# Attention operands loaded in their final layout, and half of the probability copies moved to ScalarE

### What is the reference?

```python
k_sum = k.reshape(B, H, nb, block, D).max(axis=3)        # 24 blocks of 32 keys
v_sum = v.reshape(B, H, nb, block, D).mean(axis=3)
scores_l = scale * np.matmul(q, k.transpose(0, 1, 3, 2))
mask_l = np.abs(pos[:, None] - pos[None, :]) < window    # window of 16
scores_s = scale * np.einsum('bhsd,bhnd->bhsn', q, k_sum) + np.log(block)
scores_all = np.concatenate([np.where(mask_l, scores_l, -1e9), scores_s], axis=-1)
a = np.exp(scores_all - scores_all.max(axis=-1, keepdims=True))
a = a / (np.sum(a, axis=-1, keepdims=True) + 1e-09)
return np.matmul(a, np.concatenate([v, v_sum], axis=2))
```

### What does the change do?

The host hands over keys with features in rows (two heads to 128 rows), queries with features in rows and zeros where the other head lies, and values already cut into overlapping windows with the column of ones. Each is one transfer a pair, with two buffers each. The transposes, their copies and the queries' scale factor are gone; the scale now sits in the mask step on VectorE. ScalarE copies the turned probabilities of tiles 0, 2 and 4 of each pair, one tile later in its own order, VectorE those of 1, 3 and 5.

```diff
-    put("mask", -mask)
+    put("mask", mask / SCALE)
...
+        kT = a(2 * KTW).rearrange("p (b s) -> p b s", b=2)
...
-            def load_qk(i):
-                for raw, dram, signal in ((k_raw, k_dram, k_in), (q_raw, q_dram, q_in)):
-                    for hh in range(2):
-                        sp.dma_start(raw[:, :, hh, :], dram[bass.ds(2 * i + hh, 1)].rearrange("a p t d -> p (a t) d")).then_inc(signal, 16)
+            def load_k(i, par):
+                sp.dma_start(kT[:, par, PRE:PRE + S], k[i]).then_inc(k_in[par], 16)
+
+            def load_q(i, par):
+                sp.dma_start(qT[:, par].rearrange("p u h q -> p (u h q)"), q[i]).then_inc(q_in[par], 16)
 
             def load_v(i, par):
-                for hh in range(2):
-                    vh = v_dram[bass.ds(2 * i + hh, 1)].rearrange("a s d -> (a s) d")
-                    early, late = vW[NB:NB + HQ, par, :, hh, 0:D], vW[NB + HQ:KW, par, :, hh, 0:D]
-                    sp.dma_start(early[PRE:HQ, 0], vh[0:FIRST, :]).then_inc(v_in[par], 16)
-                    rest = vh[FIRST:FIRST + (UNITS - 1) * HQ, :].rearrange("(u p) d -> p u d", p=HQ)
-                    sp.dma_start(early[:, 1:UNITS], rest).then_inc(v_in[par], 16)
-                    sp.dma_start(late[:, 0:UNITS - 1], rest[0:WK - HQ]).then_inc(v_in[par], 16)
-                    lo = FIRST + HQ * (UNITS - 1)
-                    sp.dma_start(late[0:S - lo, UNITS - 1], vh[lo:S, :]).then_inc(v_in[par], 16)
+                sp.dma_start(vW[NB:KW, par].rearrange("p u h e -> p (u h e)"), v_win[i]).then_inc(v_in[par], 16)
...
-            load_qk(0)
+            load_k(0, 0)
+            load_q(0, 0)
             sp.dma_start(cst[:, P:late], consts[:, P:late]).then_inc(consts_in, 16)
             sp.wait_ge(v_cleared, 2)
             sp.wait_ge(blocks_set, 1)
             load_blocks(0, 0)
             load_v(0, 0)
+            load_k(1, 1)
             load_blocks(1, 1)
+            load_q(1, 1)
             def next_pair(i, par, more=True, constants=False):
 
-                sp.wait_ge(qk_ps, 3 * (i + 1))
-                load_qk(i + 1)
+                sp.wait_ge(av_ps, ST * i + SIX)
+                load_v(i + 1, 1 - par)
                 if more:
                     sp.wait_ge(vsum_ok, i + 1)
                     load_blocks(i + 2, par)
+                    sp.wait_ge(kwin_ok, i + 1)
+                    sp.wait_ge(kmax_ok, i + 1)
+                    load_k(i + 2, par)
                 if constants:
                     sp.dma_start(cst[:, late:], consts[:, late:]).then_inc(tables_in, 16)
-                sp.wait_ge(av_ps, ST * i + SIX)
-                load_v(i + 1, 1 - par)
+                if more:
+                    sp.wait_ge(s_ps, ST * (i + 1))
+                    load_q(i + 2, par)
...
-            def windows(i, par):
+            def windows(i, par, first=False):
 
                 half = UNITS // 2
-                early = kT[:, 0:S].rearrange("p (u n) -> p u n", u=UNITS)
-                late = kT[:, HQ:].rearrange("p (u n) -> p u n", u=UNITS)[:, :, 0:WK - HQ]
-                pool.wait_ge(qk_sb, 3 * i + 1)
+                early = kT[:, par, 0:S].rearrange("p (u n) -> p u n", u=UNITS)
+                late = kT[:, par, HQ:].rearrange("p (u n) -> p u n", u=UNITS)[:, :, 0:WK - HQ]
+                pool.wait_ge(k_in[par], 16 * ((i + 2) // 2))
+                if not first:
+                    pool.wait_ge(masked_ok, ST * (i - 1) + THREE)
                 pool.sem_inc(waited, 1)
                 pool.tensor_copy(k_win[:, par, 0:half, NB:NB + HQ], early[:, 0:half])
-                pool.wait_ge(qk_sb, 3 * i + 2)
-                pool.sem_inc(waited, 1)
                 pool.tensor_copy(k_win[:, par, half:UNITS, NB:NB + HQ], early[:, half:UNITS])
                 pool.tensor_copy(k_win[:, par, :, NB + HQ:KW], late).then_inc(kwin_ok, 1)
...
-            def stage(i, par, piece):
-
-                act.wait_ge(qk_ps, 3 * i + piece + 1)
-                if piece == 0:
-                    act.activation(kT[:, PRE:PRE + 512], Q_BANK[:, :], ACT.Copy).then_inc(qk_sb, 1)
-                    return
-                lo, n, at = (0, 256, 256) if piece == 1 else (256, 512, 0)
-                if piece == 1:
-                    act.activation(kT[:, PRE + 512:PRE + S], Q_BANK[:, 0:256], ACT.Copy)
-                for hh in range(2):
-                    r = slice(D * hh, D * hh + D)
-                    queries = Q_BANK[r, at:at + n].rearrange("p (u q) -> p u q", q=HQ)
-                    last = act.activation(qT[r, par, lo // HQ:(lo + n) // HQ, hh, :], queries, ACT.Copy, scale=-SCALE)
-                last.then_inc(qk_sb, 1)
...
+            def probs_out(i, t):
+
+                u = ST * i + t
+                act.wait_ge(pT_sb, u + TWO)
+                act.wait_ge(pT_ps, u + 1 + THREE)
+                act.wait_ge(av_ps, u + SIX - 1)
+                act.activation(pT[0:KG, t % 2].rearrange("p a h q -> p (a h q)"), T_BANK[t % 2][0:KG, 0:2 * P], ACT.Copy).then_inc(pT_sb, 1)
...
-                    if 1 <= t < 4 and not last_pair:
-                        stage(i + 1, 1 - par, t - 1)
+                    if t % 2 == 1:
+                        probs_out(i, t - 1)
...
-                                                    scale=1.0, scalar=3.0e38, op0=ALU.add, op1=ALU.min, accum_out=neg_max[:, slot + a:slot + a + 1])
+                                                    scale=-SCALE, scalar=3.0e38, op0=ALU.add, op1=ALU.min, accum_out=neg_max[:, slot + a:slot + a + 1])
...
+                dve.wait_ge(pT_sb, u + TWO)
                 dve.wait_ge(pT_ps, u + 1 + THREE)
                 dve.wait_ge(av_ps, u + SIX - 1)
                 dve.tensor_copy(pT[0:KG, t % 2].rearrange("p a h q -> p (a h q)"), T_BANK[t % 2][0:KG, 0:2 * P]).then_inc(pT_sb, 1)
...
-                    probs_out(i, t)
+                    if t % 2 == 1:
+                        probs_out(i, t)
...
-            def stage(i, par, piece):
-                def turn(raw, t, at):
-                    return pe.transpose(Q_BANK[:, at:at + P], raw[:, t].rearrange("p h d -> p (h d)"), ident)
-
-                if piece == 0:
-                    pe.wait_ge(k_in, 32 * (i + 1))
-                    for t in range(4):
-                        last = turn(k_raw, t, P * t)
-                elif piece == 1:
-                    pe.wait_ge(q_in, 32 * (i + 1))
-                    pe.wait_ge(qk_sb, 3 * i + 1)
-                    for t in range(2):
-                        turn(k_raw, 4 + t, P * t)
-                        last = turn(q_raw, t, 256 + P * t)
-                elif piece == 2:
-                    pe.wait_ge(qk_sb, 3 * i + 2)
-                    for t in range(4):
-                        last = turn(q_raw, 2 + t, P * t)
-                last.then_inc(qk_ps, 1)
...
-                    pe.wait_ge(qk_sb, 3 * i + 3)
+                    pe.wait_ge(q_in[par], 16 * ((i + 2) // 2))
...
-                    if t < 3 and not last_pair:
-                        stage(i + 1, 1 - par, t)
...
+    arrays["in_k"] = np.ascontiguousarray(arrays["in_k"].reshape(PAIRS, 2, S, D).transpose(0, 1, 3, 2)).reshape(PAIRS, 2 * D, S)
+    queries = np.zeros((PAIRS, 2, D, UNITS, 2, HQ), np.float32)
+    for hh in range(2):
+        queries[:, hh, :, :, hh] = arrays["in_q"].reshape(PAIRS, 2, UNITS, HQ, D)[:, hh].transpose(0, 3, 1, 2)
+    arrays["in_q"] = queries.reshape(PAIRS, P, UNITS * 2 * HQ)
+    values = np.zeros((PAIRS, 2, PRE + S + HQ, DV), np.float32)
+    values[..., D] = 1.0
+    values[:, :, PRE:PRE + S, 0:D] = arrays["in_v"].reshape(PAIRS, 2, S, D)
+    rows = HQ * np.arange(UNITS)[None, :] + np.arange(WK)[:, None]
+    arrays["v_win"] = np.ascontiguousarray(values[:, :, rows].transpose(0, 2, 3, 1, 4)).reshape(PAIRS, WK, UNITS * 2 * DV)
```

More of the change, by code:

```diff
@@ L168, in with_gates, with build @@
     return np.ascontiguousarray(np.concatenate([consts[:, :lo], gates, consts[:, hi:]], 1))
-def build(nc, q, k, v, w1, w2, ch1, ch2, consts, four, out):
+def build(nc, q, k, v, w1, w2, ch1, ch2, v_win, consts, four, out):
     cols = shape_constants()[0]
@@ L216, in build @@
         a = Cut(arena)
-        q_raw, k_raw = (a(ST * P).rearrange("p (t h d) -> p t h d", t=ST, h=2) for _ in range(2))
         qT = a(4 * S).rearrange("p (b u h q) -> p b u h q", b=2, u=UNITS, h=2)
-        kT = a(KTW)
         k_win = a(2 * UNITS * KW).rearrange("p (b u n) -> p b u n", b=2, u=UNITS)
@@ L346, in pair_of @@
             return [sem(f"{name}{i}") for i in range(n)]
-        ident_in, consts_in, tables_in, cleared, v_cleared, k_in, q_in = sems("ident_in consts_in tables_in cleared v_cleared k_in q_in")
-        v_in = pair_of("v_in")
-        qk_ps, qk_sb, kmax_ok, ksum_ok, kwin_ok, halved, vsum_ok, vmean_ok = sems("qk_ps qk_sb kmax_ok ksum_ok kwin_ok halved vsum_ok vmean_ok")
+        ident_in, consts_in, tables_in, cleared, v_cleared = sems("ident_in consts_in tables_in cleared v_cleared")
+        k_in, q_in, v_in = pair_of("k_in"), pair_of("q_in"), pair_of("v_in")
```

(41 more changed lines are left out.)

### What does the profiler show before the change?

How to read it: one execution, slowest core, us unless ns; L and a number is a source line. 1 busy time by engine, 2 the same in 40 slices (tenths; PEclk the granted TensorE clock), 3 DMA queues, 4 the chain that set the end, 5 groups by cost and what they waited for, 6 DMA issues and landing times.

```text
span 594.2 us, 10243 instructions
## 1 busy us (share of the span) xinstructions
PE 566.6 (95%) x3096; PEld 466.6 (79%) x3097; DVE 333.0 (56%) x931; ACT 241.8 (41%) x456; POOL 122.5 (21%) x135
## 2 busy tenths in 40 slices
PE   3799998999999999999999999999999999999997
PEld 2677977878878888888668888888888888888886
DVE  3878689668872684532677745554533434533333
ACT  3578766545322472321227333334333333332331
POOL 5666645303710001000100422004100000200000
PEclk9999999869999999999999999999999999999999
DMA  8979843893556553821125500000100000100001
GB/s 155 186 157 197 165 94 111 298 376 117 206 185 242 178 177 104 302 99 35 58 85 213 213 1 0 1 0 1 71 2 0 2 1 0 72 0 1 0 1 71
DMA packets 62103, 61.98 MB, mean 104 GB/s; under 512 B 45488, under 2 KB 45744, under 8 KB 61040
## 3 DMA queue, kind: packets, MB, share of 16 engines
q1 hardware_dynamic: 57328, 47.79, 28.7%
q0 software_dynamic: 3440, 11.32, 5.0%
q10 hardware_dynamic: 1296, 2.38, 1.3%
HBM read 48.58 MB, written 12.89 MB: 103 GB/s over the span
## 4 chain that ended last, share of the span: by engine, by line
PE 87%; DVE 6%; issue 2%; ACT 2%; DMA 2%; DVEq 0%; SPq 0%; ACTq 0%; POOL 0%; POOLq 0%
PE bank L2197 22%; PE bank L2184 22%; PE bank L1988 12%; PE bank L2015 11%; PE bank L1849 3%; PE bank L1822 2%; PE bank L1892 2%; PE bank L1874 2%; PE bank L1858 2%; PE bank L2000 1%; PE bank L1884 1%; PE bank L1976 1%; PE bank L2135 1%; DVE parts L1499 1%; PE bank L2091 1%
## 5 line engine op out<-in xcount | busy, mean ns | idle before, releaser
L2184 PE MATMUL bank<-parts 128*128 128x512 f32 x576 | 139.7, 392 | 0.4 <-DVE parts L1499 0.4
L2197 PE MATMUL bank<-parts 128*128 128x512 f32 x576 | 138.2, 389 | 0.0
L2197 PEld LDWEIGHTS bank<-parts 128*128 128x128 f32 x576 | 108.2, 188 | 22.4
L2184 PEld LDWEIGHTS bank<-parts 128*128 128x128 f32 x576 | 107.4, 188 | 22.7 <-issue 0.6
L1499 DVE TENSOR_TENSOR parts<-arena,parts 128x512 fp32r<-128x512 f32 (+1 forms) x108 | 78.2, 755 | 76.8 <-ACT parts L953 75.1
L1988 PE MATMUL bank<-parts 128*128 128x512 f32 x312 | 77.8, 406 | 1.1 <-DVE parts L1499 1.1
L2015 PE MATMUL bank<-parts 128*128 128x512 f32 x312 | 77.0, 398 | 0.8 <-DVE parts L1499 0.8
L1988 PEld LDWEIGHTS bank<-parts 128*128 128x128 f32 x312 | 59.6, 195 | 13.7 <-issue 1.6
L2015 PEld LDWEIGHTS bank<-parts 128*128 128x128 f32 x312 | 57.0, 188 | 12.3 <-DVE parts L1499 1.3
L953 ACT ACTIVATE parts<-arena 128x512 fp32r<-128x512 f32 x48 | 30.2, 630 | 82.9 <-PE bank L2197 82.9
L1792 DVE SCALAR_TENSOR_TENSOR parts<-bank,parts 128x512 fp32r<-128x512 f32 x48 | 33.2, 691 | 46.8 <-ACT parts L990 46.7
(11 more groups left out here) (247 smaller groups left out, 664.7 us busy)
## 6 DMA issues: line engine op xcount, KB each, us to landing
mid<-in_moe_w SPq DMA_DIRECT2D x16, 512.0 KB, 5.9
arena<-in_moe_w SPq DMA_DIRECT2D x16, 512.0 KB, 6.3
arena<-in_moe_w_ch SPq DMA_DIRECT2D x2, 2048.0 KB, 7.8
arena<-in_moe_w_ch SPq DMA_DIRECT2D x4, 1024.0 KB, 9.1
arena<-in_k SPq DMA_DIRECT2D x16, 192.0 KB, 3.3
arena<-in_q SPq DMA_DIRECT2D x16, 192.0 KB, 4.1
mid<-in_v SPq DMA_DIRECT2D x16, 192.0 KB
x_all<-folded_y SPq DMA_DIRECT2D x6, 512.0 KB, 6.4
```

What stands on the lines that cost most here:

```text
L2184: last = pe.matmul(bank[2 + f % 2][:, 0:GN], w[:, f % 2, r], x[:, par, c, :], start=(c == 0 and w is m1_hi and x is cT_hi), stop=(c == DC ...
L2197: last = pe.matmul(bank[4 + t][:, :], x[:, f % 2, r], w[:, f % 2, :], start=(f == 0 and x is g_hi and w is m2_hi), stop=(f == MC - 1 and w ...
```

### How fast was the old version?

| what | value |
|---|---|
| median of 3 runs | 595.13 us (592.87 to 597.75) |
| the profiled execution's own time | 596.45 us |
| its span in the profile | 594.2 us |
| TensorE busy | 566.6 us (95%) |
| VectorE busy | 333.0 us (56%) |
| ScalarE busy | 241.8 us (41%) |
| GpSimd busy | 122.5 us (21%) |
| TensorE's share of the chain that ended last | 87% |
| HBM read and written | 48.58 and 12.89 MB |

### What was predicted before the run?

The prediction took TensorE to bound the attention; 8.5 us of staging, 2.5 us at the start and half of a 2.4 us wait for raw keys gave 12 to 13 us gained, so 582 us, range 573 to 592.

### What happened to the run time?

Run time went up by 8.9%.

The changed kernel takes 649.11 us (median of 4 runs, 646.48 to 652.29) against 596.01 us before: a ratio of 1.0894, 95% interval 1.0861 to 1.0927, so 53 us slower. All of it lies ahead of the experts: their first product starts at 121.92 us before and at 174.96 us after, 53.0 us later; from there to the end it is 472.3 us before (594.2 less 121.9) and 471.8 us after (646.8 less 175.0).

What follows compares the result with a forecast made beforehand.

Steps and rivals of the forecast that it cites:

- TensorE bounds the attention: Attention stage, 45 to 60 us: TensorE carries nearly everything, busy 13.55 of 15 us, with the clock at 1.00.
- The change takes away transposes and copies: Attention: 96 staging transposes (17.4 us busy) and their copies go; VectorE and ScalarE each end about 10 us lighter.
- The strongest way to be slower: TensorE, with less to do per pair, gets half clock for 30 us more, costing about 15 us; run near 598 us.
- 12 to 13 us gained: Sum of all gains, all ahead of the experts, for a predicted 582 us.
- the 2.5 us at the start: Start of the attention: first scores come about 2.5 us sooner, as keys no longer wait for transpose, copy and second transpose.
- the 8.5 us counted for the staging: Seven pairs after the start: of about 10 us of staging transposes on the chain, 8.5 us counted as gained.
- 1.2 us in each: The staging gain per pair: 8.5 us counted over seven pairs, where staging held 1.4 us in each.
- the loop that the prediction had named: Attention pairs: the loop through mask, exponential and turn takes over, so only 8.5 of 10 us counted as gained.
- The experts move up unchanged: After the attention: the whole gain lies ahead of the experts, whose work only starts earlier.

### Why was the prediction wrong?

The main cause of the 53 us is the shape of one load. The ready-made value windows come as 94 rows, and a load of 94 rows did not spread over the 16 DMA engines: its 94 packets (one a row) went about two at a time and took 12.2 to 15.4 us, more than the 10 us that a pair of heads took before, and what stood behind it in the queue waited. With the table padded to 96 rows and nothing else changed, the kernel took 595.9 us, not 649.1; with the 94 rows split into 80 and 14, 595.9 us; and the kernel before with this one load put in took 642.8 us. So the load is enough to make 47 of the 53 us, and without its narrow shape none is left. With 92 and 2 rows, where up to four packets were in flight, the kernel took 626.4 us.

The packets that waited tell the same. Beside a load of 94 rows 8 of the 48 packets of the value blocks (two loads of 24 rows) came late, and 16 of the 128 packets of a load of keys or queries; beside the load of 92 rows it was 16 of 48 and 32 of 128, twice the share.

The Trainium skill states the rule on its page "DMA: Bandwidth & Descriptors", section "Why a DMA increments its semaphore by 16 and not by 1": a load that SyncE issues runs on the largest number of engines up to 16 that divides the outermost dimension of both its source and its destination. By that rule 94 gives 2, 92 gives 4, 24 gives 12, and 80, 96 or 128 give 16. The trace agrees: about 2 and 4 packets were in flight for the narrow loads, and the late packets are the share of two engines in 12 (8 of 48) and in 16 (16 of 128), or of four engines (16 of 48, 32 of 128). For 80 and 96 rows it shows up to 11.8 and 13.6 in flight beside other loads. The records name no engine, so that the narrow loads share their two or four with the others is read from these counts.

Step by step:

- *TensorE bounds the attention, 13.55 of 15 us.* Right for the kernel before. But it was read as if the bound would stay with the engines that compute.
- *The change takes away transposes and copies, and gives ScalarE half of the probability copies.* Right in size: VectorE's copies fell from 20.0 to 10.0 us, ScalarE got 9.0. **This is also the step that failed**: it lists what engines gain and lose and leaves the new loads out of the sum, as if they cost nothing. They were in the diff, 94 rows in one load in place of eight loads, and the transfers were already busy at a share of 1.11 from 45 to 60 us. That one load cost 47 us when it was put alone into the kernel before. The other loads pay as well: some of their packets queue behind the value load. The value blocks, which GpSimd adds up before it fills the next pair's key windows, kept GpSimd waiting 75.2 us, and the key windows kept TensorE waiting 35.8 us.
- *The strongest way to be slower: TensorE is granted half its clock for longer, some 598 us.* Half the clock came, 78.5 us of the span against 13.7, but as a consequence of the narrow load: TensorE had stood idle (busy 0.33 of 4 us from 98 to 102 us, where the longest stretch at half the clock begins), and with 96 rows it is 14.3 us. It does have a price. The fifth pair lasts 29.6 us (94.18 to 123.73), most of it at 0.50 and 5.1 us of it a wait for the 404 KB of constants, which come late, against 16.3 us before (60.92 to 77.23).
- *12 to 13 us gained.* Not even with the load mended: 96 rows took 595.9 us, a ratio of 0.9991 (0.9957 to 1.0025). Of its terms, the 2.5 us at the start came as said at first: the first scores start at 9.36 us where they started at 11.97. But the second pair started at 31.76, not earlier than the 30.32 of before, since GpSimd waited 10.2 us for value blocks that lay behind other loads. And of the 8.5 us counted for the staging little came: from the second pair on the pairs followed one another at 10.0, 10.0 and 9.1 us against 10.3, 10.3 and 10.0. The change had issued the value blocks after the value windows, which wait for the pair before. With the blocks issued first again the kernel took 591.1 us, and with that at the start too 589.0 us, a ratio of 0.9878 (0.9835 to 0.992). So about 7 of the 12 to 13 us are there once the loads stand in the right order (in its profiled execution, the fastest of its four, the experts start 9.7 us sooner than before). The rest is a term that was sized too large: with the blocks first in both places the second to fourth pairs took 9.1 to 9.8 us, about 0.9 us less a pair than before, and the fifth, with the gate's work beside it, 16.1 us against 16.3, where the forecast had 1.2 us in each. In the second to fourth pairs the chain that ended last then runs through the mask, the exponential and the turn, the loop that the prediction had named; that this loop holds the rest is read from the chain, and no run tried it.
- *The experts move up unchanged.* They started 53.0 us later, but unchanged they were: 472.3 and 471.8 us from their first product to the end.

### What carries over to other kernels?

When a change merges loads or lays data out anew, put the loads into the sum: for each, the count of its outermost rows, how many packets a similar load keeps in flight in the trace, and what is queued behind it. A count like 94 is mended with two rows of padding or a split into 80 and 14. Then ask which load feeds the engine whose work gates the next stage, and issue that one first: with the wide load in place the kernel without its 96 transposes took 595.9 us, no less than before, and 589.0 us once the loads of the value blocks were issued first.

### What did the runs show of the hardware that was not expected?

- A narrow load holds up wide ones. Loads of queries and keys with 128 rows landed 18.7 and 21.2 us after issue beside the 94-row load, and 5.2 and 7.2 us with 96 rows; 404 KB of constants took 22.2 and 7.0 us. The mean share of the DMA engines was only 0.30 to 0.51 from 30 to 105 us beside the 94-row load, so here a low average did not mean a free path.
- The issue itself can be held up: two loads of value blocks took 7.02 us to issue at 15.68 us, behind the narrow loads, against 0.71 us at 15.67 us with 96 rows.
- The granted clock fell to 0.5 several times within the starved attention, and then stayed there for 34 us on end (from 100.7 us), while TensorE was busy in 30.0 of the 30 us from 105 to 135 us, with 178 products.
